# Three token buffers, interleaved folds and one weight block turned with split operands, ahead of two chained gated layers

**Profile.** How to read it: one execution, slowest core, us unless ns; L and a number is a source line. 1 busy time by engine, 2 the same in 40 slices (tenths; PEclk the granted TensorE clock), 3 DMA queues, 4 the chain that set the end, 5 groups by cost and what they waited for, 6 DMA issues and landing times.

```text
span 951.5 us, 14312 instructions
## 1 busy us (share of the span) xinstructions
PE 941.9 (99%) x4136; PEld 767.4 (81%) x4136; DVE 739.6 (78%) x1161; ACT 589.8 (62%) x1066; POOL 648.4 (68%) x526
## 2 busy tenths in 40 slices
PE   9999999999999999999999999999999999999998
PEld 4767888888888888888888888888888888888886
DVE  5979988888888988998767767676676667667666
ACT  4556445545455454555677667777767767777765
POOL 3228778889888889799476666756656665765452
PEclk9999999999999999999999999999999999999999
DMA  9721011211211310303700200110020011001001
GB/s 368 222 73 33 34 44 45 72 54 44 83 50 38 119 40 22 125 24 121 274 2 1 77 11 0 44 44 1 1 87 0 1 44 44 1 1 44 1 1 44
DMA packets 23937, 55.53 MB, mean 58 GB/s; under 512 B 7838, under 2 KB 14762, under 8 KB 23114
## 3 DMA queue, kind: packets, MB, share of 16 engines
q1 hardware_dynamic: 22780, 51.10, 15.0%
q0 software_dynamic: 960, 3.54, 1.0%
q10 hardware_dynamic: 144, 0.26, 0.1%
HBM read 34.66 MB, written 20.24 MB: 58 GB/s over the span
## 4 chain that ended last, share of the span: by engine, by line
PE 93%; DVE 2%; issue 1%; ACT 1%; DVEq 0%; ACTq 0%
PE bank L1194 24%; PE bank L1135 20%; PE bank L1214 9%; PE bank L1216 9%; PE bank L1215 9%; PE bank L1170 7%; PE bank L1171 7%; PE bank L1172 7%; PE bank L1052 0%; DVE val L881 0%; DVE gate L881 0%; PE bank L1080 0%; DVE even L872 0%; DVE bank L792 0%; PE bank L1058 0%
## 5 line engine op out<-in xcount | busy, mean ns | idle before, releaser
L444 POOL TENSOR_TENSOR gl<-gv,gh 128x502 fp32r<-128x502 f32 x189 | 241.2, 1287 | 184.1 <-ACT gh L686 184.1
L426 POOL TENSOR_TENSOR al<-act_,ah 128x502 fp32r<-128x502 f32 x144 | 189.5, 1337 | 4.7 <-ACT ah L592 4.7
L936 DVE TENSOR_TENSOR gv<-sn,bank 128x502 f32<-128x502 f32 x192 | 129.7, 676 | 50.5 <-ACT sn L678 48.3
L686 ACT ACTIVATE gh<-gv 128x502 fp32r<-128x502 f32 x192 | 118.5, 617 | 81.4 <-DVE gv L936 81.1
L928 DVE SCALAR_TENSOR_TENSOR rem<-rnd,bank 128x502 f32<-128x502 int32 x192 | 125.4, 673 | 55.5 <-ACT rnd L671 55.1
L421 POOL TENSOR_TENSOR act_<-gate,val 128x502 f32<-128x502 f32 x72 | 113.0, 1570 | 69.6 <-DVE val L881 63.3
L592 ACT ACTIVATE ah<-act_ 128x502 fp32r<-128x502 f32 x144 | 89.5, 625 | 105.2 <-PE bank L1172 49.3
L678 ACT ACTIVATE sn<-rem 128x502 f32<-128x502 f32 x192 | 119.0, 620 | 52.3 <-DVE rem L928 52.3
L1214 PE MATMUL bank<-gh,wo 128*128 128x502 f32 x380 | 148.6, 391 | 0.1
L1216 PE MATMUL bank<-gh,wo 128*128 128x502 f32 x380 | 148.2, 390 | 0.0
L1215 PE MATMUL bank<-gl,wo 128*128 128x502 f32 x380 | 147.9, 389 | 0.0
(11 more groups left out here) (137 smaller groups left out, 1715.5 us busy)
## 6 DMA issues: line engine op xcount, KB each, us to landing
xin<-xq SPq DMA_DIRECT2D x6, 1032.0 KB, 6.3
x_d<-xr SPq DMA_DIRECT2D x6, 1004.0 KB, 3.8
xr<-x_d SPq DMA_DIRECT2D x6, 1004.0 KB, 4.8
out<-yo SPq DMA_DIRECT2D x10, 502.0 KB, 2.8
wo_d<-wot SPq DMA_DIRECT2D x8, 512.0 KB, 2.6
wo<-wo_d SPq DMA_DIRECT2D x8, 512.0 KB, 4.7
w_d<-w2t SPq DMA_DIRECT2D x4, 896.0 KB, 4.7
w2b<-w_d SPq DMA_DIRECT2D x8, 448.0 KB, 6.0
```

The lines of the kernel that those rows point to most:

```text
L426: nc.gpsimd.tensor_tensor(al[:, f % 2, s, :], act_[:, s, :], ah[:, f % 2, s, :].bitcast(F32), ALU.subtract).then_inc(a_lo, 1)
L444: nc.gpsimd.tensor_tensor(gl[:, e, :], gv[:, e, :], gh[:, e, :].bitcast(F32), ALU.subtract).then_inc(g_lo, 1)
L936: nc.vector.tensor_tensor(gv[:, e, :], sn[:, e % 2, :], bank_of(q, (C11, C12, C22, CHAIN)[e]), ALU.mult).then_inc(gvs, 1)
```

**Timings so far.**

- time, median of 3: 955.38 us (952.70 to 956.31)
- profiled execution, its own time: 953.28 us
- its span: 951.5 us
- TensorE (PE) busy: 941.9 us, 99%
- VectorE (DVE) busy: 739.6 us, 78%
- ScalarE (ACT) busy: 589.8 us, 62%
- GpSimd (POOL) busy: 648.4 us, 68%
- granted TensorE clock: 1.0 in the whole span
- TensorE on the chain that ended last: 93% of the span

**Reference program.**

```python
# x: (2, 3008, 256)
X = np.fft.fft(x, axis=1)
X = np.fft.fft(X, axis=2)
x = X.real.astype(np.float32).reshape(6016, 256)
# first layer: w_gate, w_val (256, 1536), w_out (1536, 256)
x = (1.0 / (1.0 + np.exp(-(x @ w_gate))) * (x @ w_val)) @ w_out
# second layer: w_in (256, 2048), w_out (2048, 256)
h = x @ w_in
out = (h * np.cos(h)) @ w_out
```

**Modification.** Tokens get three buffers (`xin`) instead of two, and the folded tile two (`gg`), and VectorE's folds of tile i+1 are put between those of tile i. The last weight block is turned by twelve fp32r matmuls with split operands (`turn_split`): the table `draw` and the block are split into high and low parts by ScalarE and VectorE (`dhl`, `wh`, `wl`). The even part is made for one u after the other; a bank holds the sums (or the differences) of both q, so that the mirror is two operations of twice the width, and ScalarE copies in twice as many pieces of half the width. The first layer's output weights have four staging buffers and are loaded and split at other places, the order of ScalarE's and VectorE's work around batch 1's even part is another, and in tile 0 of chunk 0 VectorE makes the gate before it takes the value's even sum.

```diff
@@ -74,20 +74,22 @@
     put = lambda name, at, shape, dt=F32: place(nc, name, at, [P, *shape], dt)
 
     SP_ = PAIRS + 4
-    ph, pl, qh, ql = (put(n, i * SP_, [PAIRS], F32R) for i, n in enumerate(("ph", "pl", "qh", "ql")))
+    pq = put("pq", 0, [4, SP_], F32R)
+    ph, pl, qh, ql = (pq[:, i, 0:PAIRS] for i in range(4))
     W0 = 4 * SP_
     wch, wcl, wsh, wsl = (put(n, W0 + i * 2 * F1, [2 * F1], F32R) for i, n in enumerate(("wch", "wcl", "wsh", "wsl")))
     R = W0 + 8 * F1
 
-    xin = put("xin", R, [2, 2, 4, ROW])
+    xin = [put(f"xin{i}", at, [2, 4, ROW]) for i, at in enumerate((R, R + 2064, R + 10784))]
     tt = put("tt", R + 4128, [2, 2, 2 * P])
-    gg = put("gg", R + 5152, [2, 4, P])
-    xoh, xol = put("xoh", R + 6176, [NX, 2, 2, P], F32R), put("xol", R + 11808, [NX, 2, 2, P], F32R)
+    gg = [put(f"gg{i}", at, [2, 4, P]) for i, at in enumerate((R + 5152, R + 13312))]
+    xoh, xol = put("xoh", R + 6176, [NX, 2, 2, P], F32R), put("xol", R + 25504, [NX, 2, 2, P], F32R)
     xe, es = put("xe", R + 21672, [B, M, 4, P]), put("es", R + 24744, [2, 2 * EH[0]])
     todd = put("todd", R + 14880, [M, 2, 2, ODD], F32R)
     tev = put("tev", R + 19392, [2, M, 2, EH[0]])
     fbuf = put("fbuf", R + 28464, [2, 3, ODD])
     draw = put("draw", R + 28464, [HALVES * CW])
+    dhl = put("dhl", R + 28976, [2, HALVES * CW], F32R)
     nyq_row = put("nyq_row", R + 30720, [2, EH[0]])
     ident = put("ident", R + 31744, [P], F32R)
     zero = put("zero", R + 31872, [512], F32R)
...
@@ -126,6 +128,7 @@
     RESTS = (1, 0, 2, 3, 4, 5)
     FREED = {3: 1, 4: 0, 5: 3}
     lows = lambda i, n: 2 * RESTS.index(i) + n + 1
+    wh, wl = pq[:, 0, WC:2 * WC], pq[:, 1, WC:2 * WC]
     turns = draw[:, :].rearrange("p (h n) -> p h n", h=HALVES)
     PX, QX, PH, QH = banks[4:8]
     X_OF, H_OF = (PX, QX), (PH, QH)
...
@@ -135,7 +138,7 @@
     BG, AG, BV, AV = banks[0:4]
     YB = [[banks[4], banks[5]], [banks[6], banks[7]]]
     o1 = lambda t, i: t[:, i * (T1 // NO):(i + 1) * (T1 // NO), :]
-    stage1 = lambda i: (stage[:, i % 2, 0:T1 // NO * D] if i else stage0[:, :]).rearrange("p (t n) -> p t n", n=D)
+    stage1 = lambda i: stage[i][:, :, :]
 
     U = banks[0:4]
     YC = [[banks[4], banks[5]], [banks[6], banks[7]]]
...
@@ -147,11 +150,13 @@
 
     col = lambda b, u: slice(b * BK + FO[u], b * BK + FO[u] + FU[u])
     rows = lambda q: slice(0, P - q)
+    mirrored = lambda b, u, half: slice(b * BK + FO[1 + u] + half * EH[u], b * BK + FO[1 + u] + (FU[1 + u] if half else EH[u]))
 
     d_in, id_in, w_in = sem("d_in"), sem("id_in"), [sem(f"w_in{i}") for i in range(4)]
-    x_in = [sem("x_in0"), sem("x_in1")]
+    x_in = [sem(f"x_in{i}") for i in range(3)]
     odd_in, ev_in = [sem(f"odd_in{m}") for m in range(M)], [sem(f"ev_in{i}") for i in range(2 * M)]
     w0_in = sem("w0_in")
+    d_hi, d_lo, w_hi, w_lo = (sem(n) for n in ("d_hi", "d_lo", "w_hi", "w_lo"))
     zeros, blank = sem("zeros"), sem("blank")
     w_done, w_rest, wt_hi, wt_lo = (sem(n) for n in ("w_done", "w_rest", "wt_hi", "wt_lo"))
     sums, fold_e, fold_o, seq_s, seq_d = (sem(n) for n in ("sums", "fold_e", "fold_o", "seq_s", "seq_d"))
...
@@ -191,9 +196,9 @@
             sp.dma_start(wraw[i % 4][:, :], w1[i]).then_inc(w_in[i % 4], 16)
 
         def load_x(i):
-            if i >= 2:
-                sp.wait_ge(fold_o, i - 1)
-            sp.dma_start(xin[:, i % 2, :, :, :].rearrange("p d q n -> p (d q n)"), xq[i]).then_inc(x_in[i % 2], 16)
+            if i >= 3:
+                sp.wait_ge(fold_o, i - 2)
+            sp.dma_start(xin[i % 3][:, :, :, :].rearrange("p d q n -> p (d q n)"), xq[i]).then_inc(x_in[i % 3], 16)
 
         def load_o1(i):
             sp.dma_start(stage1(i), o1(wo1.rearrange("(t p) n -> p t n", p=P), i)).then_inc(o1_in[i], 16)
@@ -211,7 +216,9 @@
         load_w(5)
         load_x(4)
         load_x(5)
+        sp.wait_ge(fold_o, XT - 2)
         load_o1(0)
+        load_o1(1)
         sp.wait_ge(wt_lo, 2 * WCH)
         for i, t in enumerate((wsh, wsl)):
             sp.dma_start(nyq_w[i:i + 1, :], t[P - 1:P, :].bitcast(F32)).then_inc(wn_out, 16)
...
@@ -242,14 +249,12 @@
         sp.wait_ge(fold_o, XT - 1)
         load_nyq(0, 0, 2 * ODD, nyq_in)
         sp.wait_ge(xo_lo, XT)
-        for i in (1, 2):
+        for i in (2, 3):
             load_o1(i)
         store_odd(1)
         sp.wait_ge(nyq_out, 64)
         sp.wait_ge(fold_o, XT)
         load_nyq(1, 0, 2 * ODD, nyq_all)
-        sp.wait_ge(o1_lo, 2)
-        load_o1(3)
         store_even()
         sp.wait_ge(nyq_out, 192)
         for b in range(B):
...
@@ -370,10 +375,10 @@
         for i, t in enumerate((qh, ql)):
             nc.gpsimd.memset(t[96:P, :].bitcast(F32), 0.0).then_inc(blank, 1)
             pool.wait_ge(blank, 1 + i)
-        for m, (done, count) in enumerate(((x_in[1], 16), (x_in[0], 32), (x_in[1], 32))):
+        for m, (done, count) in enumerate(((x_in[1], 16), (x_in[2], 16), (x_in[0], 32))):
             pool.wait_ge(done, count)
             pool.dma_start(todd[:, m, :, :, :].rearrange("p c s n -> p (c s n)"), todd_in[m]).then_inc(odd_in[m], 16)
-        pool.wait_ge(x_in[0], 48)
+        pool.wait_ge(x_in[1], 32)
         for i in range(2 * M):
             pool.dma_start(tev[:, i // M, i % M, :, :].rearrange("p c n -> p (c n)"), tev_in[i]).then_inc(ev_in[i], 16)
 
...
@@ -516,23 +521,29 @@
                     act.wait_ge(blank, 2)
                     nc.scalar.activation(dst[rows(q), col(b, u)], fbuf[rows(q), q, i, :], ACT.Copy).then_inc(o_hi, 1)
 
-        def even_hi(b, n):
-            u, q = n // 2, n % 2
-            act.wait_ge(e_mix, 8 * b + 2 * n + 2)
+        def even_hi(b, u):
             act.wait_ge(w_done, 2 * WCH)
             act.wait_ge(blank, 2)
-            nc.scalar.activation((ph, qh)[q][rows(q), col(b, 1 + u)], EV[u][q][rows(q), 0:FU[1 + u]], ACT.Copy).then_inc(e_hi, 1)
+            for half in range(2):
+                act.wait_ge(e_mix, 4 * b + 2 * u + half + 1)
+                dst = mirrored(b, u, half)
+                for q in range(2):
+                    at = q * EH[u]
+                    nc.scalar.activation((ph, qh)[q][rows(q), dst], EV[u][half][rows(q), at:at + dst.stop - dst.start], ACT.Copy).then_inc(e_hi, 1)
 
         def even_copy(b, u):
             act.wait_ge(e_half, 2 * b + u + 1)
             if b:
-                act.wait_ge(e_mix, 4 * u + 4)
+                act.wait_ge(e_mix, 2 * u + 2)
             nc.scalar.activation(es[:, u, 0:2 * EH[u]], EV[u][0][:, 0:2 * EH[u]], ACT.Copy).then_inc(e_cp, 1)
 
-        def even_lo(b, n):
-            u, q = n // 2, n % 2
-            act.wait_ge(e_rest, 4 * b + n + 1)
-            nc.scalar.activation((pl, ql)[q][rows(q), col(b, 1 + u)], EV[u][q][rows(q), 0:FU[1 + u]], ACT.Copy).then_inc(e_lo, 1)
+        def even_lo(b, u):
+            for half in range(2):
+                act.wait_ge(e_rest, 4 * b + 2 * u + half + 1)
+                dst = mirrored(b, u, half)
+                for q in range(2):
+                    at = q * EH[u]
+                    nc.scalar.activation((pl, ql)[q][rows(q), dst], EV[u][half][rows(q), at:at + dst.stop - dst.start], ACT.Copy).then_inc(e_lo, 1)
 
         def nyq_even(u):
             act.wait_ge(nyq_done, u + 1)
...
@@ -542,6 +553,8 @@
         act.dma_start(draw[:, :], dtab).then_inc(d_in, 16)
         act.wait_ge(zeros, 2)
         nc.scalar.activation(scrap[:, 0:4], scrap[:, 4:8], ACT.Sigmoid)
+        act.wait_ge(d_in, 16)
+        nc.scalar.activation(dhl[:, 0, :], draw[:, :], ACT.Copy).then_inc(d_hi, 1)
         turned_hi(0)
         turned_hi(1)
         odd_x_hi(0)
@@ -554,35 +567,38 @@
         turned_hi(3, (1,))
         turned_hi(4)
         odd_x_hi(2)
+        act.wait_ge(w_in[1], 32)
+        nc.scalar.activation(wh, wraw[1][:, :], ACT.Copy).then_inc(w_hi, 1)
         turned_lo(3)
         odd_x_hi(3)
         turned_lo(4)
         turned_hi(5)
-        copy_h(0, (0,))
         odd_x_hi(4)
-        copy_h(0, (1,))
+        copy_h(0)
         turned_lo(5)
-        even_copy(0, 0)
-        even_copy(0, 1)
-        odd_hi(0)
-        odd_x_hi(5)
-        for n in range(4):
-            even_hi(0, n)
-        for n in range(4):
-            even_lo(0, n)
 
         def out1_hi(i):
             act.wait_ge(o1_in[i], 16)
             nc.scalar.activation(wo[:, i, 0, :, :], stage1(i), ACT.Copy, scale=SCALE1).then_inc(o1_hi, 1)
 
+        act.wait_ge(fold_o, XT)
+        out1_hi(0)
+        even_copy(0, 0)
+        even_copy(0, 1)
+        odd_x_hi(5)
+        odd_hi(0, (0,))
+        even_hi(0, 0)
+        odd_hi(0, (1,))
+        even_hi(0, 1)
+        even_lo(0, 0)
+        even_lo(0, 1)
+        even_copy(1, 0)
         copy_h(1)
-        out1_hi(0)
-        for u in range(2):
-            even_copy(1, u)
-        for n in range(4):
-            even_hi(1, n)
-        for n in range(4):
-            even_lo(1, n)
+        even_copy(1, 1)
+        even_hi(1, 0)
+        even_lo(1, 0)
+        even_hi(1, 1)
+        even_lo(1, 1)
 
```

(188 more changed lines are left out.)

**After the run.** Change in run time: -0.51%.

The changed kernel takes 949.30 us (median of 5, 948.67 to 949.84) against 953.68 us of the kernel before in its five runs; the ratio is 0.9949, with a 95% interval from 0.9934 to 0.9964. The kernel before was run again beside the experiments, 16 times: 953.38 us (952.77 to 954.88). The 955.38 us of the three first runs was high. So the change brings 4.1 us by the medians, 4.4 us if the five runs of the kernel before are taken that stood beside its own.

A forecast was written before the change was run, and what follows sets the result against it. The prediction took TensorE to bound the kernel, in the changed stage too. Its terms, 1.1 + 0.9 + 0.7 + 0.4 = 3.1 us off 955.4, gave 952.2 us, with a range of 949.6 to 955.4 us.

The forecast's parts named there:

- ceiling of 4.2 us: TensorE's path in the changed stage: winning all of its idle time there would give 4.2 us.
- the two waits behind batch 0: TensorE's idle 1.3 us before the first layer and 1.4 us in the first tiles, counted at 0.9 and 0.7 us.
- the front: Work ahead of batch 1: the low-part wait and the last block's turn, counted at 1.1 and 0.4 us.
- The wait in the first tiles: First tiles, VectorE's evacuation sets the pace: 0.7 of 1.4 us goes, with the first gate earlier and extra splits later.
- The wait ahead of the first layer: Between batch 1's even part and the first layer: new order removes half to all of 1.3 us, counted 0.9.
- The last block's low part: Before the second even table: TensorE's 1.1 us wait for this copy goes, u = 0's even part being done first.
- The split turn: Last weight block: twelve fp32r matmuls take 2.8 us where the turn took 3.1, so 0.4 us go.
- The strongest way to the other side: ScalarE's sixteen narrow copies per batch: TensorE waits some 2 us before batch 1's even part and first value group; about 956.5 us.
- the two outcomes that got the chances 0.22 and 0.72: Whole kernel: faster by over 0.5%, chance 0.22; within 0.5%, chance 0.72.

**Why the prediction was wrong: two waits taken at half, and the transfers left out.**

**Main cause of the outcome.** The profiles show no wait of TensorE behind the first 100 us, and 2.9 of the 4.1 us gained are idle time of TensorE between batch 1's even part and the first layer's second output product. With only the splits of output weights and of batch 1's odd part put back beside tiles 1 and 2 the kernel took 950.85 us, 1.55 us more than the changed kernel's 949.30; with these, batch 1's order and tile 0's order put back together it took 952.21 us. Three rearrangements make up these 2.9 us: the places of the splits (1.55 us), the gate ahead of the value's even sum in tile 0 (up to 0.95 us) and batch 1's order (about 0.6 us). The largest single part is a rearrangement on VectorE, not a saving of work: its busy time is 739.6 us before and 740.4 us after.

**What bounds the kernel.** The prediction said that TensorE does, and that only its idle time in the first stage and the shorter turn could be won. That was right, up to 0.3 to 0.5 us behind the first 100 us that nothing explains. That its ceiling of 4.2 us (3.8 us of waits and 0.4 us for the turn) is close to the 4.1 us that came is partly luck: the two waits behind batch 0 gave 2.9 us where 1.6 was counted, and the front about 0.9 us where 1.5 was.

**The wait in the first tiles: the step that failed.** The prediction counted 0.7 of 1.4 us, on the ground that the gate starts earlier and the splits come later. Putting the splits back alone cost 1.55 us, and a single wait of 1.2 us came back, in the same place as in the kernel before. Two VectorE instructions make it, a split of 1.44 us in tile 1 and one of 1.05 us between the two value operations of tile 2. VectorE has no idle time between them, so both delay the value that TensorE waits for: by about 0.6 and 1.0 us, as far as the timelines tell. With them out of the first three tiles the wait is zero, not half. In these first four tiles TensorE has a single output product (2.8 us) between its groups to cover VectorE's delay; from tile 4 on the same instructions cost nothing that the profile shows. The timeline before showed both splits in VectorE's unbroken work ahead of the wait: the term could have been taken whole. The earlier gate, which the prediction named for the same term, is not part of these 1.55 us and comes on top.

**The wait ahead of the first layer: low.** It was counted at 0.9 us. The start of the first group must be read together with tile 0 behind it, since TensorE now waits 0.46 us there for the other low part, as the prediction had foreseen. From the Nyquist rows to the first output product the time fell from 12.94 to 11.29 us, by 1.65. With batch 1's order put back it was 11.82 us; with the gate put back behind the even sum and the splits back at their old tiles, too, 12.77 us. So the order gives 0.5 us (0.6 with what it costs ahead of the Nyquist rows), the gate up to 0.95, and 0.2 us is left for the merged mirrors and the earlier end of VectorE's folds. The gate first in tile 0 was not undone alone. By the times alone the order's share is known less well: 1.2 us by the medians, but two of its five executions had a lower mean clock (0.998), and in the profiled one of the two the clock fell after a wait that the order doesn't cause.

**The last block's low part: the wait went, the time didn't follow.** The prediction counted 1.1 us for it. The new order does take that wait out: the stretch with batch 0's even part fell from 8.42 to 7.11 us. But TensorE then met the transfers. In the profiled execution it waited 1.4 us for the third odd table, which took 10.2 us to land instead of 6.2, and batch 1 started no earlier than before. In three other executions with the same front the wait was 0.2, 0.3 and 1.8 us; in the first two the Nyquist rows came 0.7 and 0.6 us earlier than before. All of the front together, with everything behind it put back, gave 0.9 us (ratio 0.9991, interval 0.9980 to 1.0002), against 1.5 us counted, and part of that may be the unexplained 0.45 us of the long stretch to the last matmul.

**What the front is held by.** Most likely not one late table but the sum of the transfers. They fill the DMA engines from 10 to 32 us at 417 GB/s. Loading tokens at the old pace ended the wait for the table and brought waits of TensorE for a weight block (0.8 us) and of VectorE for tokens: 949.25 us. Issuing the table 6 us earlier brought a wait for the even tables (0.8 us): 948.93 us. Three token buffers only change who waits. (That fewer bytes would end the waits was not tried.) The prediction said that three buffers remove nothing by themselves, which was right, but it never asked what the early loads would collide with. The Trainium skill ("DMA: Bandwidth & Descriptors", section "Queues, rings and completion order") says that each DMA engine takes its queues in turn, packet by packet. The traces agree in part: from 28 to 30 us the two queues moved 58 and 62 packets, SyncE's 0.47 and GpSimd's 0.37 MB, where before the change SyncE's had moved only 0.07 and GpSimd's 0.58 MB; but from 26 to 28 us it was 97 and 27 packets. The Trainium skill ("DMA: Bandwidth & Descriptors", section "Specifications") gives 435 GB/s as the ceiling of the path into SBUF; the 417 GB/s measured here lie 4% below it.

**The split turn: nothing.** Counted at 0.4 us. It does end 2.9 us after its start, against 3.1 and 3.6 us for the plain one in two profiles, but the kernel with the plain turn took 949.32 us, the same. What would wait next is data: the third odd table.

**The strongest way to the other side** was ScalarE, with twice as many and narrower copies. It cost 0.5 us once, in tile 0, and nothing else that the waits show. Four narrow copies took 0.99 us together where the two wide ones had taken 0.86, so twice as many copies were hardly dearer. (The forecast of 956.5 us for this case is 0.3 us above what 952.2 and two waits of 2 us give.)

**The base.** The predicted 952.2 us was 955.4 less 3.1 (952.3, rounded down). The kernel before is at 953.4 us by 16 further runs, so 2.0 us of the distance between 952.2 and 949.3 belong to the three runs that the number started from; the other 1.0 us is the gain, 4.1 for 3.1. The range ended at 949.6 us, 1.6 us below what the full 4.2 us give from 955.4; from 953.4 the full 4.2 us lead to 949.2, outside it. The measured ratio, 0.9949 (0.9934 to 0.9964), lies on the border between the two outcomes that got the chances 0.22 and 0.72.

**What to carry to other kernels.**

In the first tiles of a pipeline, before the bound engine has work in hand, side work on an evacuating engine delays the bound one by its length less what idle time that engine has: here splits of 1.44 and 1.05 us cost 1.55 us together. Moved three tiles later they were free, for changing a list of numbers. Where the transfers of a stage fill the DMA engines, a freer buffer, an earlier issue or a shorter piece of TensorE's work moved the wait to the next load and left the time; count bytes over rate before counting waits. And when a wait is credited, follow the engine that is waited for back to where it last stood idle: all its side work since then is in the wait, not only the piece next to it. If all of that is moved away, count the whole wait, not a share.

**What the runs showed of the hardware.**

Twelve fp32r matmuls of 512 columns took 2.9 us where four plain f32 ones of the same size took 3.1 to 3.6 us, so three split products are a little cheaper than a plain f32 one: 0.69 us against 0.8 to 0.9 us per 512 columns.

The stream into SBUF kept 417 GB/s for 22 us (420 GB/s with the table issued early), with one core running. The landing time of a transfer of 1,032 KB in it was 12.0 us, and 7.5 us with the tokens at the old pace (medians); the landing time followed what was issued ahead of it and not its own size.

With batch 1's order put back, TensorE stood idle for 1.8 us, worked for 1.5 us at a granted clock of 1.0 and then had 0.5 (1.2 GHz) for 3.4 us, which cost 1.6 us. After the idle time of 1.4 us in the changed kernel's profile the clock stayed at 1.0.
